# Attention with a hashing mask, a routed MoE and a dense layer: q and k given transposed, bits from one product, query tiles in groups of three

## The diff under test

The host now gives q and k transposed, stacked once as q over k (stack) and once as k over q (flip), and v with its rows laid out by partition. TensorE no longer turns q and k, and ScalarE no longer copies them. One plain fp32 product of 384 columns with proj_st gives the bits of q and of k; VectorE compares all 128 rows at once, and two DMA copies from SBUF to SBUF move the bits to rows 0 to 63 of q2 and k2. GpSimd makes the parts of q and k from whole heads of 768 columns. Probabilities are gathered for three query tiles before the product with v, whose matmuls then have 384 columns, and pt_lo is made by one operation per tile. The turned outputs are copied by ScalarE unscaled, and GpSimd multiplies them by the reciprocals. The MoE and dense stages are untouched.

```diff
@@ inputs, on the host
-    args: q, k, v as they are
+    qt, kt = (a.transpose(0, 1, 3, 2).reshape(b * h, d, s) for a in (q, k))
+    vp = v.reshape(b * h, s // P, P, d).transpose(0, 2, 1, 3).reshape(b * h, P, s // P * d)
+    stack = np.ascontiguousarray(np.concatenate([qt, kt], axis=1))
+    flip = np.ascontiguousarray(np.concatenate([kt, qt], axis=1))
@@ SyncE: loads, and the bits moved by copies from SBUF to SBUF
-                for dst, src in ((q_in, q_v), (k_in, k_v)):
-                    for c in range(2):
-                        sp.dma_start(dst[:, u, :, c, :], src[bass.ds(h, 1)].rearrange("o p i d -> (o p) i d")).then_inc(
-                            first_q if dst is q_in and isinstance(h, int) and h == 0 else head_in[u], 16)
+            def bits_out(h, u):
+                sp.wait_ge(bits_cut, 2 * h + 2)
+                sp.sem_inc(load_due, 1)
+                if not (isinstance(h, int) and h < 2):
+                    sp.wait_ge(scored, NT * (h - 1))
+                    sp.sem_inc(load_due, 1)
+                sp.dma_start(q2[0:D, u, :].bitcast(F32), both_bits[0:D, :]).then_inc(bits_in[u], 16)
+                sp.dma_start(k2[0:D, u, :].bitcast(F32), both_bits[D:P, :]).then_inc(bits_in[u], 16)
...
-            with sp.Fori(1, ITERS) as it:
-                load_head(it, 0)
-                load_head(it, 1)
+            with sp.Fori(1, ITERS - 1) as it:
+                load_stack(2 * it + 1, 1)
+                load_flip(2 * it + 1, 1)
+                bits_out(2 * it, 0)
+                load_v(2 * it, 0)
+                load_stack(2 * it + 2, 0)
+                load_flip(2 * it + 2, 0)
+                bits_out(2 * it + 1, 1)
+                load_v(2 * it + 1, 1)
                 for z in range(per_turn):
                     zero_slots(per_turn * it + (z - per_turn))
-            for t in range(per_turn * (ITERS - 1), SLOT_TILES):
+            load_stack(HEADS - 1, 1)
+            load_flip(HEADS - 1, 1)
+            bits_out(HEADS - 2, 0)
+            load_v(HEADS - 2, 0)
+            bits_out(HEADS - 1, 1)
+            load_v(HEADS - 1, 1)
+            for t in range(per_turn * (ITERS - 2), SLOT_TILES):
                 zero_slots(t)
@@ GpSimd: split of a head in six pieces, and the normalising
-                copy(hi[:, par, cols], raw[:, p % 2, :]).then_inc(hi_sem, 1)
-                G.tensor_tensor(lo[:, par, cols], raw[:, p % 2, :], hi[:, par, cols].bitcast(F32), ALU.subtract).then_inc(split_sem, 1)
-                copy(k1[0:D, par, cols], k2[0:D, par, cols].bitcast(F32)).then_inc(kfix_sem, 1)
-                copy(k2[D:P, par, cols], kbits[D:P, :], PENALTY).then_inc(kfix_sem, 1)
+                if part == 0:
+                    copy(flip[D:P, u, :], flip[D:P, u, :], SCALE).then_inc(q_scaled, 1)
+                    copy(k1[D:P, u, :], stk[D:P, u, :]).then_inc(split_sem[u], 1)
+                    copy(k1[0:D, u, :], flip[0:D, u, :]).then_inc(split_sem[u], 1)
+                elif part == 1:
+                    copy(q1[0:D, u, :], stk[0:D, u, :], SCALE).then_inc(split_sem[u], 1)
+                    copy(q2[D:P, u, :], flip[D:P, u, :]).then_inc(split_sem[u], 1)
+                elif part == 2:
+                    G.tensor_tensor(k2[D:P, u, :], stk[D:P, u, :], k1[D:P, u, :].bitcast(F32), ALU.subtract).then_inc(split_sem[u], 1)
+                else:
+                    G.tensor_tensor(q1[D:P, u, :], flip[D:P, u, :], q2[D:P, u, :].bitcast(F32), ALU.subtract).then_inc(split_sem[u], 1)
...
-                G.tensor_tensor(lg[:, bass.ds(at, 2), :], lg[:, bass.ds(at, 2), :], scaled_o[:, :, D:], ALU.add).then_inc(lg_sem, 1)
-                G.tensor_tensor(x_sb[:, bass.ds(at, 2), bass.ds((h % H) * D, D)], scaled_o[:, :, 0:D],
-                                ones_e[:, 0:1].rearrange("p (a b) -> p a b", b=1).to_broadcast([P, 2, D]), ALU.mult).then_inc(x_sem, 1)
+                G.tensor_tensor(lg_part[:], turned_o[:, half, :, D:], share.to_broadcast([P, 3, 2 * E]), ALU.mult).then_inc(lg_part_sem, 1)
+                G.tensor_tensor(x_sb[:, bass.ds(at, 3), bass.ds((h % H) * D, D)], turned_o[:, half, :, 0:D],
+                                share.to_broadcast([P, 3, D]), ALU.mult).then_inc(x_sem, 1)
+                pool.wait_ge(lg_part_sem, w + 1)
+                G.tensor_tensor(lg[:, bass.ds(at, 3), :], lg[:, bass.ds(at, 3), :], lg_part[:], ALU.add).then_inc(lg_sem, 1)
@@ GpSimd: its order in the loop over pairs of heads
+                    if r == 0:
+                        split(3, 2 * it + 1, 1)
+                        pool.wait_ge(split_sem[1], PIECES * it + 6)
+                    if r == 2:
+                        split_v(2 * it + 1, 1)
+                    if 3 <= r < 7 and not last:
+                        split(r - 3, 2 * it + 2, 0, 4 * it)
...
+                    if r % 3 == 1 and not (first and r < 6):
+                        n = r // 3 - 2
+                        place_o(4 * it + n, 2 * it + n // 2, n % 2)
                     if last and r % 2 and r >= 5:
                         split_piece(0, (r - 5) // 4, (r - 5) // 2 % 2)
@@ ScalarE
-                A.activation(raw[:, p % 2, :], src, ACT.Copy, scale=SCALE if p < 3 else 1.0).then_inc(raw_sem, 1)
-                for c in range(2):
-                    a = PAIR + c * TW
-                    ins = A.activation(scaled_o[:, c, :], o_ps[:, a:a + TW], ACT.Copy, scale=recip[:, c:c + 1])
+                A.activation(turned_o[:, half].rearrange("p c t -> p (c t)"), prep_ps[:, 0:3 * TW], ACT.Copy).then_inc(taken, 1)
@@ VectorE
-                    V.tensor_scalar(q2[D:P, par, cols], prep_ps[D:P, PAIR:], 0.0, q_off[D:P, 0:1], ALU.is_gt, ALU.subtract).then_inc(qbits_sem, 1)
-                    V.tensor_scalar(kbits[D:P, :], prep_ps[D:P, PAIR:], 0.0, k_off[D:P, 0:1], ALU.is_gt, ALU.subtract).then_inc(kbits_sem, 1)
+                V.tensor_scalar(both_bits[:, c * TRIO:(c + 1) * TRIO], src[:, 0:TRIO], over[:, 0:1], worth[:, 0:1], ALU.is_gt, ALU.mult).then_inc(bits_cut, 1)
...
-                for j in range(2):
-                    dve.wait_ge(pt_hi_sem, 2 * g + j + 1)
-                    V.tensor_tensor(pt_lo[:, w, j, :, c * P:(c + 1) * P], pt_ps[:, j, 0:HALF].rearrange("p (k q) -> p k q", q=P),
-                                    pt_hi[:, w, j, :, c * P:(c + 1) * P].bitcast(F32), ALU.subtract).then_inc(pt_lo_sem, 1)
+                dve.wait_ge(pt_hi_sem, 2 * g + 2)
+                V.tensor_tensor(pt_lo[:, r // 3 % 2, :, at].rearrange("p (j k) q -> p j k q", j=2),
+                                pt_ps[:, :, 0:HALF].rearrange("p j (k q) -> p j k q", q=P),
+                                pt_hi[:, r // 3 % 2, :, at].bitcast(F32).rearrange("p (j k) q -> p j k q", j=2), ALU.subtract).then_inc(pt_lo_sem, 1)
@@ TensorE
-                    last = T.transpose(prep_ps[:, c * P:(c + 1) * P], src[:, par, 2 * (p % 3) + c].rearrange("p c d -> p (c d)"), ident[:])
-                T.matmul(prep_ps[:, PAIR:], proj_st[:], hi[:, par, cols], start=True, stop=False)
-                T.matmul(prep_ps[:, PAIR:], proj_st[:], lo[:, par, cols], start=False, stop=True).then_inc(bits_sem, 1)
+                pe.wait_ge(stk_sem[u], 16 * (h // 2) + 16)
+                T.matmul(dst[:, 0:TRIO], proj_st[:], stk[:, u, c * TRIO:(c + 1) * TRIO], start=True, stop=True).then_inc(bits_sem, 1)
...
                 pe.wait_ge(exp_sem, g + 1)
+                after(pe, pt_lo_sem, g)
                 for j in range(2):
-                    after(pe, pt_lo_sem, 2 * g - 1 + j)
...
-                for i in range(NT):
+                for i in chunks:
                     for c, src in enumerate((pt_hi, pt_lo)):
-                        last = T.matmul(o_ps[:, 0:PAIR], v12[:, n // 3 % 2, i, :], src[:, n % 2, i // 3, i % 3, :],
+                        last = T.matmul(o_ps[:, 0:TRIO], v12[:, n // 2 % 2, i, :], src[:, n % 2, i, :],
                                         start=i == 0 and c == 0, stop=i == NT - 1 and c == 1)
@@ TensorE: order in the loop
                     if not (last and r >= 10):
                         scores(g + 2, r + 2, 2 * it + (r + 2) // 6)
                     turn_probs(g, r)
+                    if r % 3 == 0:
+                        if not (first and r < 3):
+                            times_v(w, n, h, (0, 1))
+                        if not last:
+                            pe.wait_ge(bits_cut, 4 * it + 4 + r // 3)
+                            if not (first and r < 6):
+                                pe.wait_ge(taken, w)
+                            bit_values(4 * it + 4 + r // 3, 2 * it + 2 + r // 6, r // 6, r // 3 % 2, prep_ps)
+                    elif not (first and r < 3):
+                        if r % 3 == 1:
+                            times_v(w, n, h, (2, 3, 4, 5))
+                        else:
...
+                            turn_o(w, h, 2 * HEADS if last else 4 * it + 4 + r // 3 + 1)
```

(157 more changed lines are left out.)

317 lines of the change are left out of this document (132 added, 185 removed).

## The computation

```python
# batch 2, 8 heads, seq 768, head_dim 64; proj is 64 x 6; all fp32
q_bits = (q @ proj > 0); k_bits = (k @ proj > 0)          # 6 bits each
mask = q_bucket[:, :, :, None] == k_bucket[:, :, None, :]  # all six bits agree
scores = where(mask, q @ k.T / sqrt(64), -1e9)
attn = softmax(scores);  x = attn @ v                      # -> (1536, 512)
# MoE: noisy top-2 of 8 experts, each relu(x @ w1[e]) @ w2[e], 512 -> 1024 -> 512
# dense: h = x @ w_in (512 x 2048); out = (h - tanh(h)) @ w_out
```

## Baseline

| what | before |
|---|---|
| median of 3 runs | 1040.34 us (1038.33 to 1045.03) |
| span of the profiled execution | 1040.0 us |
| PE busy over the span | 920.5 us (89%) |
| PEld busy | 779.6 us (75%) |
| DVE busy | 468.3 us (45%) |
| ACT busy | 395.1 us (38%) |
| POOL busy | 522.5 us (50%) |

### Profiler output for the unedited kernel

One profiled execution on the slowest core, in us unless ns is written; L12 is line 12 of the kernel. 1 busy time (PEld: TensorE's weight loads), 2 busy tenths in 40 slices (PEclk: granted clock), 3 DMA queues, 4 the chain that ended last, 5 costly groups with the idle time before them and its releaser, 6 DMA issues.

```text
span 1040.0 us, 17597 instructions
## 1 busy us (share of the span) xinstructions
PE 920.5 (89%) x4994; PEld 779.6 (75%) x4995; DVE 468.3 (45%) x898; ACT 395.1 (38%) x884; POOL 522.5 (50%) x648
## 2 busy tenths in 40 slices
PE   5899999999996019999999999999379999999997
PEld 3888888888885018888888888887257887887886
DVE  3798998989997302111112221111255323423222
ACT  1777887878886002222222222222012222222222
POOL 6467666666666589369191837469494000000000
PEclk9999999999999559999999999999679999999999
DMA  5414324315432355354242515244431001001001
GB/s 90 108 40 117 78 39 116 78 38 116 130 131 82 141 189 186 91 193 157 93 163 81 182 70 202 74 159 152 130 124 41 21 21 61 21 1 41 1 1 40
DMA packets 101177, 98.70 MB, mean 95 GB/s; under 512 B 69648, under 2 KB 69648, under 8 KB 100624
## 3 DMA queue, kind: packets, MB, share of 16 engines
q1 hardware_dynamic: 89232, 70.91, 23.3%
q10 hardware_dynamic: 8064, 14.68, 4.0%
q0 software_dynamic: 3840, 12.59, 3.7%
HBM read 71.42 MB, written 26.74 MB: 94 GB/s over the span
## 4 chain that ended last, share of the span: by engine, by line
PE 59%; DVE 4%; issue 3%; POOL 2%; DMA 2%; ACT 1%; DVEq 0%; ACTq 0%; POOLq 0%
PE h_ps L1072 5%; PE y_ps L1119 5%; PE h_ps L1074 5%; PE y_ps L1120 5%; PE y_ps L1121 5%; PE h_ps L1073 5%; PE d_ps L1172 4%; PE d_ps L1174 4%; PE d_ps L1173 4%; PE g_ps L1148 4%; PE g_ps L1150 4%; PE g_ps L1149 4%; PE ht_ps L1104 2%; POOL x_slots L530 2%; PE xgt_ps L1062 1%
## 5 line engine op out<-in xcount | busy, mean ns | idle before, releaser
L479 POOL TENSOR_TENSOR w<-w_raw,w 128x1024 fp32r<-128x1024 f32 x80 | 191.7, 2396 | 6.7
L382 POOL TENSOR_SCALAR w<-w_raw 128x1024 fp32r<-128x1024 f32 x80 | 86.0, 1076 | 118.5 <-PE y_ps L1121 118.5
L879 DVE TENSOR_TENSOR ht_lo<-ht_ps,ht_hi 128x512 fp32r<-128x512 f32 x56 | 36.1, 687 | 232.7 <-ACT ht_hi L666 232.7
L576 ACT ACTIVATE probs<-sc_ps,stats 128x768 f32<-128x768 f32 x96 | 95.5, 995 | 17.9 <-DVE stats L734 16.5
L758 DVE TENSOR_TENSOR pt_lo<-pt_ps,pt_hi 128x384 fp32r<-128x384 f32 x192 | 97.9, 550 | 1.5 <-ACT pt_hi L585 1.4
L732 DVE TENSOR_REDUCE one_max<-sc_ps 128x1 f32<-128x768 f32 x96 | 91.9, 957 | 14.9 <-PE sc_ps L980 12.6
L980 PE MATMUL sc_ps<-k,q 128*128 128x384 f32 x384 | 87.1, 350 | 10.6 <-POOL k L382 7.7
L675 ACT ACTIVATE y_sb<-y_ps 128x512 f32<-128x512 f32 x28 | 16.8, 599 | 208.5 <-PE y_ps L1121 208.5
L1072 PE MATMUL h_ps<-w,xt_hi 128*128 x224 | 90.7, 405 | 0.1
L585 ACT ACTIVATE pt_hi<-pt_ps 128x384 fp32r<-128x384 f32 x192 | 84.6, 492 | 15.2 <-PE pt_ps L991 14.5
L1119 PE MATMUL y_ps<-w,ht_hi 128*128 x224 | 87.9, 393 | 2.2 <-DVE ht_lo L879 2.2
(11 more groups left out here) (150 smaller groups left out, 2073.6 us busy)
## 6 DMA issues: line engine op xcount, KB each, us to landing
w_raw<-in_moe_w SPq DMA_DIRECT2D x32, 1024.0 KB, 5.1
x_slots<-zero_row SPq DMA_DIRECT2D x31, 256.0 KB, 3.8
xg<-x_slots ACTq DMA_DIRECT2D x28, 256.0 KB, 3.0
y_slots<-y_sb ACTq DMA_DIRECT2D x28, 256.0 KB, 2.0
q_in<-in_q SPq DMA_DIRECT2D x32, 192.0 KB, 3.2
k_in<-in_k SPq DMA_DIRECT2D x32, 192.0 KB, 3.9
w_raw<-in_moe_w_in SPq DMA_DIRECT2D x4, 1024.0 KB, 4.8
w_raw<-in_moe_w_out SPq DMA_DIRECT2D x4, 1024.0 KB, 5.1
```

The lines of the kernel that those rows point to most:

```text
L479: G.tensor_tensor(lo, src, hi.bitcast(F32), ALU.subtract).then_inc(w_sem, 1)
L576: A.activation(probs[:, c, :], sc_ps[:, c, :, 0:HALF], ACT.Exp, bias=stats[:, c, 1:2], scale=stats[:, c, 0:1], accum_out=rowsum[:, r % 12: ...
```

## Measured

The kernel now needs 4.1% less time.

| what | before | after |
|---|---|---|
| median | 1040.12 us (1038.33 to 1045.03, 4 runs) | 997.63 us (995.99 to 999.16, 4 runs) |
| ratio to before | | 0.9589, 95% interval 0.9562 to 0.9615 |
| span of the profiled execution | 1040.0 us | 997.3 us |

What follows compares the result with a forecast made beforehand. The prediction took no single engine as the attention stage's bound: engines wait for one another in a ring, so the period scales with busy time. 1040 - 43 (loop) - 15 (start) + 8 (end) = 990 us, range 968 to 1010.

Steps and rivals of the forecast that it cites:

- a tile falls from 3.18 to 2.73 us, because VectorE's work falls and the period follows it at 90%: Attention loop: VectorE's busy time falls from 2.86 to about 2.45 us per tile, so the period becomes 2.73 us.
- the rule of 90%: Attention loop: VectorE stays busy 90% of each tile's period, so the period scales with its busy time.
- the start gains 15 us: Start of attention: without twelve turns in series, the first product of scores comes near 15 us instead of after 30 us.
- The term of 43 us for the loop: Attention loop: 96 query tiles at 2.73 us instead of 3.18 us each save 43 us.
- The term of 8 us lost at the end: Last pair of heads: more queued zero stores before expert weights, and GpSimd's weight splits delaying its last placements, lose 8 us.
- the forecast that the MoE and dense stages stay: Behind attention: the MoE and dense stages keep their time, adding no term to the sum.
- The strongest rival: Attention loop: GpSimd 3.5 us late per head and transposes awaiting whole pt_lo keep 3.2 us, about 1055 us; slower: chance 0.03.

## Review

### Why the prediction was right, and where its reasons were wrong

**The main cause.** The kernel became faster because preparing q and k for the next heads nearly stopped costing time in the attention loop. With that preparation left out of both kernels the loop ran at 2.453 us per query tile before the change and at 2.629 us after it; with it, at 3.183 and 2.716 us. The preparation cost 0.730 us per tile before and 0.087 us after. The gain of 0.467 us per tile is this 0.643 us less 0.176 us that the rest of the change gave back. Over 96 tiles that is about 45 us at the steady rate; the whole kernel gained 42.5 us (1040.12 to 997.63). How much of the 0.643 us is less work on PE and how much fewer waits between the engines is not settled. With the turns on PE, the comparisons on VectorE and the copies on ScalarE put back into the changed kernel without their dependences, the loop lost 0.134 us per tile, but the old bit products on PE and GpSimd's work were not put back with them.

**Why the old preparation was so dear.** Stand-ins for its PE instructions (two transposes and two products of 256 columns per tile, whose results are overwritten) were put into the kernel before from which the preparation had been cut. With nothing depending on them they cost 0.288 us per tile. The other 0.442 us is what is left by subtraction, and it was not isolated by a run of its own. The trace of the kernel before points to waits: PE stood idle 0.17 us per tile (3.183 us, of which 3.02 busy), and was busy 0.28 us per tile longer than in the cut kernel with the stand-ins (3.02 against 2.74). Counted from the start of one PE instruction to the start of the next, 0.20 us of this lies in the products of scores and the transposes of the probabilities (1.52 against 1.32 us per tile), which are the same instructions in both, and 0.07 us in the preparation's own (0.53 against 0.46). The length of a record must not be read as its price here. A pair of turns in the timeline of the kernel before, and a pair of stand-ins in that of the cut kernel, each with the product behind it:

```profile
208.45 0.41 PE L948 MATMUL prep_ps<-ident,q_in 128*128 128x128 f32 x2
208.67 0.36 PE L1000 MATMUL o_ps<-pt_hi,v 128*128 128x256 f32 x1
```

```profile
151.88 0.38 PE L970 MATMUL sc_ps<-ident 128*128 128x128 f32 x2
152.01 0.37 PE L971 MATMUL sc_ps<-k,proj_st 128*128 128x256 f32 x1
```

The records take 0.41 and 0.38 us, but the next product starts 0.22 and 0.13 us after the pair does. The Trainium skill, "TensorE: Matmul & The Clock Gate", section "Step-by-step: what each phase is for", says that the drain of one matmul overlaps the fill of the next. These rows agree: the first pair's record ends 0.19 us after the next product has started.

The changed kernel has one product for both kinds of bits every third tile and no turns of q and k. GpSimd's pieces and the copies of bits from SBUF to SBUF are ready before the scores need them. The groups of the product of scores, first in the kernel before (90 to 300 us), then in the changed one (60 to 270 us), end with the idle time before them: 7.0 us behind GpSimd's last piece, and none.

```profile
L980 PE MATMUL sc_ps<-k,q 128*128 128x384 f32 x268 | 59.0, 341 | 7.0 <-POOL k L382 7.0
```

```profile
L952 PE MATMUL sc_ps<-k,q 128*128 128x384 f32 x311 | 75.8, 365 | 0.0
```

**The step "a tile falls from 3.18 to 2.73 us, because VectorE's work falls and the period follows it at 90%": right in size, wrong in its reason.** VectorE's busy time per tile was forecast at 2.45 us and is 2.475 us (136.67 us busy in 150, times 2.716), and the period came out within 0.02 us. But the period does not follow VectorE. With the removed comparisons put back on VectorE alone, which raised its busy time by 0.18 to 2.65 us per tile (143.34 in 150, times 2.775), the period rose only by 0.06 us, where the rule of 90% asks for 0.20, and the time to 1002.16 us. With the copies put back on ScalarE it stayed at 997.13 us, with the turns put back on PE it was 1007.97 us, and with all three 1009.40 us. Equal busy shares before and after are a result here, not a law. That scaling by VectorE's share hit the number was in part luck: PE's busy time fell by nearly the same part, from 3.02 to 2.57 us.

**The step "the start gains 15 us": too much by 4 to 5 us, because a row was misread.** The prediction said that the first product of scores comes only after 30 us. The row that it cited for this, 0 to 30 us of that product, holds 12 matmuls. The timeline of the kernel before has the first eight of them, and below it that of the changed one:

```profile
23.33 2.76 PE L980 MATMUL sc_ps<-k,q 128*128 128x384 f32 x8
```

```profile
12.27 2.90 PE L952 MATMUL sc_ps<-k,q 128*128 128x384 f32 x8 [4.55 <-DMA k<-both_bits]
```

The product moved from 23.33 to 12.27 us, earlier than the 15 us forecast for it, and the first exponential by 10.35 us. A window says how many instructions lie in it, and a first start has to be read from a timeline.

**The term of 43 us for the loop assumed all 96 tiles at the steady rate.** The first twelve gained 2.4 us instead of 5.6. In the timeline of the changed kernel PE stands idle a few tiles into the loop, for a load that SyncE issues late:

```profile
18.47 0.34 SPq L304 DMA_DIRECT2D stk<-in_stack  x1
```

```profile
21.72 0.95 PE L942 MATMUL prep_ps<-stk,proj_st 128*128 128x384 f32 x2 [2.85 <-DMA stk<-in_stack]
```

The load of the third head stands in SyncE's program behind the wait for the row of zeros, which GpSimd now makes only at 17.76 us, after its first splits. The bit product in PE's fixed order waits for that load, and all behind it. This is read from the trace; no run moved the wait.

**The term of 8 us lost at the end: of the right sign, 5 us in size, by other mechanisms.** The forecast said that GpSimd's weight splits, late behind stores of zeros, would hold up its placements. GpSimd did wait 5.91 us for the weights, but its last placement starts at 289.99 us, 0.14 us after the copy that it needs. The lead is 48.0 us at the 88th tile (302.32 against 254.32), 46.6 at the last exponential, 44.3 at ScalarE's last copy of the turned outputs, 44.0 at the first scatter and 42.7 at the end. The largest of these losses, 2.3 us, lies behind the last exponential. The last copy, before and after, comes 7.9 and 10.2 us after it:

```profile
333.77 0.55 ACT L601 ACTIVATE scaled_o<-o_ps,recip 128x80 f32<-128x80 f32 x2 [0.84 <-PE o_ps L1009]
```

```profile
289.48 0.37 ACT L603 ACTIVATE turned_o<-prep_ps 128x240 f32<-128x240 f32 x1 [0.98 <-PE prep_ps L984]
```

The product with v for the last group has three tiles there instead of two; that this is the reason is argued and was not tried. Behind the scatter 1.3 us are lost, so the forecast that the MoE and dense stages stay was right to about 1 us. (PE is not busy 93% in every part of them: in the kernel before it was busy 21.46 of the 40 us from 740 to 780 us.)

The 1.4 us from the 88th tile to the last exponential lie where some tiles are delayed by a tiny operation of VectorE. Two excerpts of the timeline of the changed kernel, GpSimd's weight subtractions and VectorE's operation on 128x2 values:

```profile
266.69 2.37 POOL L486 TENSOR_TENSOR w<-w_raw,w 128x1024 fp32r<-128x1024 f32 x1
271.10 2.39 POOL L486 TENSOR_TENSOR w<-w_raw,w 128x1024 fp32r<-128x1024 f32 x1
274.58 2.37 POOL L486 TENSOR_TENSOR w<-w_raw,w 128x1024 fp32r<-128x1024 f32 x1
```

```profile
264.87 0.16 DVE L738 SCALAR_TENSOR_TENSOR stats<-one_max 128x2 f32<-128x2 f32 x1
266.97 2.11 DVE L738 SCALAR_TENSOR_TENSOR stats<-one_max 128x2 f32<-128x2 f32 x1
271.11 2.39 DVE L738 SCALAR_TENSOR_TENSOR stats<-one_max 128x2 f32<-128x2 f32 x1
275.27 1.70 DVE L738 SCALAR_TENSOR_TENSOR stats<-one_max 128x2 f32<-128x2 f32 x1
```

It takes 0.16 us when free, and 1.70 to 2.39 us when it starts inside a subtraction of GpSimd; each time it ends within 0.03 us of it (266.69 + 2.37 = 269.06; 266.97 + 2.11 = 269.08). It stands between the maximum and the exponential, so it delays a whole tile: the last eleven took 3.00 us each, against the period of 2.716. In the kernel before they took 3.02 us each, and there two such operations were held, for 0.99 and 2.23 us. The meeting is thus not new; the last tiles, which gained nothing, met it three times instead of twice. The Trainium skill, "SBUF — State Buffer", section "SBUF: two separate sides", says that VectorE with two inputs in SBUF and GpSimd share one pair of ports, and that whoever starts first holds it for the whole instruction. These rows agree. With pt_lo made in halves again, each released on its own, only one of these operations was held, for 1.38 us, the last eleven tiles took 2.49 us, and the kernel 988.17 us. The half wait and the shifted meeting of the two engines can both have a part in that; no run parts them.

**The sum.** 15 + 43 - 8 = 50 us was forecast. The trace shows 10.35 us at the first tile, 37.65 us from there to the 88th, and 5.3 us lost after it: 42.7 us. The strongest rival was that the transposes' wait for the whole of pt_lo and a late GpSimd keep the period at 3.2 us. The wait is real, but with it undone the kernel gained about 9 us, not 45, and the products of scores did not wait for GpSimd in the steady loop (0.0 us in the row above). Its 1055 us also does not follow from its terms: 1040 - 15 + 8, 0.02 us on 96 tiles and 3.5 us for each of 16 heads make 1091 us.

### What to carry to other kernels

Where four engines share a loop at 80 to 95% busy, side work can cost more than its instructions on the fullest engine: here it cost 0.73 us per tile, and stand-ins for its PE instructions without dependences cost 0.29 us. Cut the side work out of both kernels to learn its price. When removed instructions are put back instead, put back all of them and check how long they hold their engine from start to start: here a part of them gave 0.134 of 0.467 us, and what the rest would have given is open. An engine shown as busy all the time can still take more work. After such a change try its parts again one by one: one operation for two halves looked cheaper on VectorE, and with the halves restored, each released on its own, the kernel was 9 us faster.

### What the runs showed of the hardware beyond what was expected

- An operation of VectorE on 128x2 values in SBUF took up to 2.39 us beside a subtraction of GpSimd over 128x1024. In the loop its mean was 358 ns, where it had been 219 ns before the change, and in the changed kernel without the preparation of q and k it was 202 ns (60 to 240 us); GpSimd's subtractions of q and k went from 256 columns at 0.74 us to 768 columns at 1.82 us.
- A record of two transposes of 128 columns lasts 0.41 us, but the next PE instruction starts 0.22 us after it. From start to start, a transpose of probabilities held PE 0.10 us in a loop where PE never stood idle, a transpose of the identity 0.07 us.
- With PE shown busy 149.97 of 150 us, instructions that held it 0.46 us per tile lengthened the period by only 0.288 us.
- After PE had stood idle for 2.85 us in the start of the changed kernel, the granted clock of the window 22 to 24 us was 0.60 and that of 24 to 26 us 0.55, near the lower of its two levels (1.2 of 2.4 GHz). Six transposes took 1.48 us there, against 0.81 us in the steady loop.
- A comparison with two scalar columns over 128x384 from PSUM took 0.668 us, where 0.65 had been estimated from 0.491 us for 64x256.
